# Nested conditional passes, a later split of expert 1 on VectorE, and an earlier wait for the pads in an attention, mixer and expert kernel

### What does this kernel compute?

```
# attention with a decaying state, for each of 2 x 8 heads, 768 steps, head size 48
state = alpha[t][:, None] * state + outer(k[t], v[t]);  y[t] = q[t] @ state
# mixer on x (2, 768, 384)
h = relu(x^T @ w_tok1) @ w_tok2;  u = x + h^T
x = u + relu(u @ w_ch1) @ w_ch2
# 8 experts; each token takes one
logits = x @ w_gate;  local = sigmoid(x @ w_local)
e[s] = argmax(logits[s]) if s == 0 or local[s] < 0.5 else e[s - 1]
out[s] = softmax(logits[s])[e[s]] * (relu(x[s] @ w1[e[s]]) @ w2[e[s]])
```

### Which lines change?

Four engines' conditional passes are nested: each condition is entered inside the one before and all are left at the end. VectorE first waits for the last chunk's scatters to have landed; it then does pieces 0 to 2 of expert 1, the low parts of expert 0's transposed rows, and pieces 3 to 5. GpSimd's wait for the pads (rows written to DRAM at the start of the second batch's attention) stands ahead of the last attention chunk instead of ahead of the first scatter.

```diff
 # SyncE; ScalarE, VectorE and TensorE alike
-            for o in range(N_OVER):
-                q = E + o
-                e = sp.value_load(over_i[0:1, o:o + 1], min_val=0, max_val=E)
-                with sp.If(e < E):
+            with ExitStack() as used:
+                for o in range(N_OVER):
+                    q = E + o
+                    e = sp.value_load(over_i[0:1, o:o + 1], min_val=0, max_val=E)
+                    used.enter_context(sp.If(e < E))
 ...
 # GpSimd
                 if s[0] == "C":
                     n = s[1]
+                    if n == NU - 1:
+                        pool.wait_ge(pads_out, 16 * 2 * E)
 ...
                 if s[0] == "M":
                     ch = s[1]
-                    if ch == 0:
-                        pool.wait_ge(pads_out, 16 * 2 * E)
 ...
 # VectorE
-            for c in range(0, 6):
+            dve.wait_ge(rows_out[NCH - 1], 16 * RT)
+            for c in range(0, 3):
                 split_piece(1, c)
             for h in range(2):
                 transposed(0, h)
+            for c in range(3, 6):
+                split_piece(1, c)
```

More of the change, by code:

```diff
@@ L805, in _ @@
             act.wait_ge(plan_ok, 4)
[L806 to L809, removed]
+            with ExitStack() as used:
+                for o in range(N_OVER):
+                    q = E + o
+                    e = act.value_load(over_i[0:1, o:o + 1], min_val=0, max_val=E)
+                    used.enter_context(act.If(e < E))
                     act.wait_ge(over_in, 32 * (o + 1))
@@ L1064, in _ @@
                 finish(q, 1)
[L1066 to L1069, removed]
+            with ExitStack() as used:
+                for o in range(N_OVER):
+                    q = E + o
+                    e = dve.value_load(over_i[0:1, o:o + 1], min_val=0, max_val=E)
+                    used.enter_context(dve.If(e < E))
                     for c in range(N_SPLIT):
@@ L1339, in _ @@
                 down(q, 1)
-            for o in range(N_OVER):
-                e = pe.value_load(over_i[0:1, o:o + 1], min_val=0, max_val=E)
-                with pe.If(e < E):
+            with ExitStack() as used:
+                for o in range(N_OVER):
+                    e = pe.value_load(over_i[0:1, o:o + 1], min_val=0, max_val=E)
+                    used.enter_context(pe.If(e < E))
                     x_transpose(E + o)
```

### What did one profiled run look like?

One profiled execution on the slowest core, in us unless ns is written; L12 is line 12 of the kernel. 1 busy time (PEld: TensorE's weight loads), 2 busy tenths in 40 slices (PEclk: granted clock), 3 DMA queues, 4 the chain that ended last, 5 costly groups with the idle time before them and its releaser, 6 DMA issues.

```text
span 478.9 us, 7748 instructions
## 1 busy us (share of the span) xinstructions
PE 444.4 (93%) x3046; PEld 430.9 (90%) x3046; DVE 272.0 (57%) x529; ACT 159.9 (33%) x315; POOL 79.2 (17%) x94
## 2 busy tenths in 40 slices
PE   4999899999999999998999999769999999999990
PEld 4998889999999899998999999548999999999990
DVE  7888553664846542463755556534385595595520
ACT  2223253132331112441253331511174474465310
POOL 2014220020220002003040100340011111121100
PEclk9999999999999999998999999887999999999996
DMA  9999215908063008701313016130627568551000
GB/s 148 198 255 174 53 49 168 214 18 165 3 148 100 0 1 330 295 3 51 99 51 99 1 18 247 50 110 7 213 96 232 202 219 263 188 189 59 30 17 20
DMA packets 76138, 57.27 MB, mean 120 GB/s; under 512 B 52402, under 2 KB 71630, under 8 KB 76096
## 3 DMA queue, kind: packets, MB, share of 16 engines
q1 hardware_dynamic: 72000, 48.80, 38.7%
q0 software_dynamic: 1792, 4.73, 2.6%
q10 hardware_dynamic: 2304, 3.16, 2.3%
HBM read 48.79 MB, written 8.68 MB: 120 GB/s over the span
## 4 chain that ended last, share of the span: by engine, by line
PE 81%; DVE 6%; DMA 4%; issue 3%; POOL 2%; ACT 1%; SPq 1%; POOLq 0%; ACTq 0%; DVEq 0%
PE bank L1094 21%; PE bank L1096 21%; PE bank L1095 21%; PE bank L1162 3%; PE bank L1111 3%; PE bank L1131 2%; PE bank L1158 2%; PE bank L1147 2%; PE bank L1249 1%; PE bank L1206 1%; PE bank L1298 1%; DMA sorted_rows<-vrow,idx_rows 1%; DMA qb<-in_q 1%; PE bank L1123 1%; POOL sorted_rows L644 1%
## 5 line engine op out<-in xcount | busy, mean ns | idle before, releaser
L933 DVE SCALAR_TENSOR_TENSOR hc_lo<-bank,hc_hi 128x384 fp32r<-128x384 f32 x48 | 26.6, 556 | 49.5 <-ACT hc_hi L733 49.5
L733 ACT ACTIVATE hc_hi<-bank 128x384 fp32r<-128x384 f32 x48 | 23.5, 491 | 90.3 <-PE bank L1096 89.6
L1094 PE MATMUL bank<-hc_hi,wc_hi 128*128 128x384 f32 x144 | 49.9, 346 | 2.2 <-ACT vrow L738 2.2
L1094 PE MATMUL bank<-ut_hi,wc_hi 128*128 128x384 f32 x144 | 49.5, 344 | 1.0 <-DVE vt L942 1.0
L1095 PE MATMUL bank<-hc_lo,wc_hi 128*128 128x384 f32 x144 | 49.0, 341 | 0.0
L1096 PE MATMUL bank<-hc_hi,wc_lo 128*128 128x384 f32 x144 | 48.9, 340 | 0.0
L1096 PE MATMUL bank<-ut_hi,wc_lo 128*128 128x384 f32 x144 | 48.3, 336 | 0.0
L1095 PE MATMUL bank<-ut_lo,wc_hi 128*128 128x384 f32 x144 | 48.3, 335 | 0.0
L942 DVE TENSOR_TENSOR vt<-bank,vt 128x384 f32<-128x384 f32 x48 | 25.9, 555 | 31.5 <-PE bank L1096 31.3
L774 ACT ACTIVATE hT_hi<-bank 128x512 fp32r<-128x512 f32 x32 | 19.1, 598 | 71.1 <-PE bank L1096 70.8
L1028 DVE SCALAR_TENSOR_TENSOR hT_lo<-bank,hT_hi 128x512 fp32r<-128x512 f32 x32 | 22.1, 691 | 28.5 <-ACT hT_hi L774 28.5
(11 more groups left out here) (181 smaller groups left out, 1149.9 us busy)
## 6 DMA issues: line engine op xcount, KB each, us to landing
raw_expert<-in_moe_w SPq DMA_DIRECT2D x16, 1536.0 KB, 7.6
route_sb<-in_moe_w_ch SPq DMA_DIRECT2D x10, 576.0 KB, 5.2
raw_late<-in_moe_w_ch SPq DMA_DIRECT2D x6, 576.0 KB, 4.7
sorted_rows<-yrow SPq DMA_DIRECT2D x16, 193.0 KB, 4.3
xg<-sorted_rows ACTq DMA_DIRECT2D x16, 193.0 KB, 3.7
ab<-in_alpha SPq DMA_DIRECT2D x12, 192.0 KB, 5.5
kb<-in_k SPq DMA_DIRECT2D x12, 192.0 KB, 5.1
qb<-in_q SPq DMA_DIRECT2D x12, 192.0 KB, 5.1
```

What stands on the lines that cost most here:

```text
L733: a.activation(hc[0][:, s[3], :], src[:, 0:TW], ACT.Relu).then_inc(mix_hi, 1)
L933: ins = d.scalar_tensor_tensor(lo, src, 0.0, hi.bitcast(F32), ALU.max, ALU.subtract)
L1094: mm(dst, left[0], right[0], start=start, stop=False)
```

### What were the times without the change?

| | before |
|---|---|
| median of 3 runs | 483.55 us |
| profiled execution, its own time | 480.72 us |
| its span | 478.9 us |
| TensorE matmul busy | 444.4 us (93%) |
| VectorE busy | 272.0 us (57%) |
| ScalarE busy | 159.9 us (33%) |
| GpSimd busy | 79.2 us (17%) |
| chain that ended last | TensorE 81%, VectorE 6%, DMA 4% |

### What happened to the run time?

The kernel now needs 2.7% less time.

The kernel after takes 467.80 us, the median of 4 runs (466.51 to 472.33), against 482.73 us for the kernel before beside it: a ratio of 0.9725 with a 95% interval of 0.9665 to 0.9785. It is faster, by more than twice what was predicted. The same kernel's executions differ by 6 to 9 us with how often TensorE's clock falls, so stretches of the traces, and not totals alone, carry what follows.

The account below looks back on a forecast made before the run. The chain of waits was taken to pass through GpSimd's long scatter before the experts. Gains of 3.4 + 1.1 + 1.5 = 6.0 us against about 482 gave 476.3 us, 8 times in 10 between 471.5 and 480.5.

Parts of the forecast that it names:

- The wait for the pads is long satisfied and should cost or save nothing: GpSimd's wait for the pads, moved ahead of the last attention chunk: already satisfied, so 0 us gained or lost.
- The end: After the last output scatter: nesting VectorE's five conditionals might save several us, or nothing if something else ends it; 1.5 us taken.
- The scatter: Hand-over from routing to experts: VectorE's splits hold back GpSimd's second last-chunk scatter, with about 3.4 us on the path.
- The clock: TensorE's first up projection: earlier rows nearly close the idle gap before half speed; half of 2.3 us counted, 1.1 us.
- The prediction's way to a slower kernel: Splits delay VectorE's transposed parts at expert 0's start by 3.7 us, longer jumps cost 2 us: about 485 us.

### Why was the prediction wrong?

The direction was right and the size was not: 476.3 us was predicted (471.5 to 480.5), and the kernel took 467.8. The gain has three main causes. The first is an instruction fetch of GpSimd's that moved off the path (3.9 us), shown by doing the same alone and by undoing it. The second is a scatter freed from VectorE's splits (4.3 us), shown by undoing half of it, with the clock that this saved (1.7 us, read from the traces and not varied alone). The third is TensorE's jumps at the end (4.0 us), shown by undoing them alone.

**"The wait for the pads is long satisfied and should cost or save nothing" is the step that failed.** The prediction left that term at nothing and didn't ask what stood between the rows and the first scatter. As a wait it costs next to nothing; its place does. In the kernel before, GpSimd began its first scatter 3.25 us after the rows were ready, with an 8 KB instruction fetch inside that gap. The new place of the wait makes GpSimd's program one instruction longer (176 in the trace for 175), since it takes an instruction more there and frees none where it stood, and the fetch then starts at 164 us, while GpSimd waits for other work. With an idle wait added to the kernel before and the pads' wait left alone, the fetch moved to the same place, the gap fell to 0.9 us, 3.7 of the 3.9 us were gained up to the next chunk's scatters and the kernel took 477.51 us against 480.91. With the pads' wait put back in the kernel after, fetch and gap (3.08 us) returned, the way to the next chunk's scatters grew by 3.6 us, and the median rose from 469.51 to 473.91 us (473.44 without its longest execution). The gap reached the end through ScalarE, whose next copy needs the scattered buffer: TensorE sat idle for 2.20 us, and 3.4 us at a clock of 0.50 (1.2 of 2.4 GHz) followed, 1.7 us lost; the two make the 3.9 us. That the fetch is GpSimd's is inferred from its moving with GpSimd's program; its queue (14) also starts a fetch at 205 us, in both kernels. The Trainium skill ("Runtime: NRT & Kernel Launch", Instruction fetch mechanics) says that an engine fetches its program ahead in blocks, with the cost of a block's border mostly hidden. The trace disagrees here, with the 3.25 us, of which 0.9 stayed when the fetch moved. I read this as a border that fell right behind a wait that ended on the critical path; the trace shows the fetch and not the border.

**The end was mis-sized: 1.5 us was taken, and 4.0 came.** The prediction named VectorE's conditionals and hedged between them and an ending that nesting can't move. It was TensorE: with its five passes alone put back one behind the other, the stretch from the last output scatter to the end was 9.6 us, as before (9.65), and with those of VectorE, ScalarE and SyncE put back it was 5.7, as after (5.63). The view of DMA queues of the kernel before had it to be read: behind TensorE's last matmul at 467.1 us a 16 KB fetch starts in each of the stretches 469 to 470, 472 to 473 and 475 to 477 us:

```profile
q8 instruction: 1, 0.02, 5.8%
...
q8 instruction: 1, 0.02, 8.7%
...
q8 instruction: 1, 0.02, 4.2%
```

I read these as the skipped passes: jumps to code that has to be fetched, some 3 us apart, where nested conditions need one jump. The gain is less than three such fetches, presumably since another ending, 5.6 us behind the scatter's start, is then reached. The same section of the Trainium skill states that a taken branch to a block not held waits for its fetch. This trace agrees, with fetches some 3 us apart on an engine that has no work left.

**The scatter was read rightly.** The prediction took it that GpSimd's scatter of the last chunk waits for VectorE's splits of the next expert's weights. It does: six splits (3.68 us) beside it made one scatter take 4.42 us instead of 0.96, three splits (1.88 us) 2.61 us, and none 0.96. The term was 3.4 us, and the last scatter indeed began 3.5 us sooner after the rows. Up to the first up projection 4.3 us came, since the transposes of the gathered rows, at the full clock, were also done sooner: it took 2.14 us from the first of them to the up projection, and 2.96 before. The Trainium skill ("GPSIMD Engine Reference", Specifications) says that GpSimd shares its interfaces to SBUF with VectorE, with contention when VectorE's instruction has two SBUF inputs; the split has two, and the trace agrees, with 4.42 us beside six splits and 0.96 alone.

**The clock was half counted.** The prediction took 1.1 us. The loss that it had read in the kernel before was 2.3 us, a first up projection at a clock of 0.50 until 329.5 us, and it took half of that as gain. Without the long scatter TensorE waited 0.83 us for the gathered rows instead of 4.29, and ran the up projection at 1.00. From the first up projection to the last output scatter 1.7 us were gained. With three splits beside the scatters the wait was 2.64 us and the clock fell for 3.4 us, between the two.

The prediction's way to a slower kernel, splits that get into the path of VectorE's work on the transposed rows, didn't come: VectorE had finished the first three splits before the gathered rows came, and the other three ran beside the up projection.

### What carries over to other kernels?

For a gap of some microseconds that the chain of waits calls "issue", look at the instruction queues in the view of DMAs: a fetch inside the gap suggests that the program's layout, and not the work, sets the time, and here one instruction more moved it. Skipped conditional blocks in a row can cost a fetch each, as TensorE's did here, so nest them where an unused one implies that the rest are unused. When an engine's operation takes several times its usual length, compare the excess with what a neighbour did in that time, and keep the neighbour's postponable work out of the stretch on the path.

### What did the runs show of the hardware that was not expected?

With an instruction fetch of 8 KB behind a wait, GpSimd began its next work 3.1 to 3.3 us late; with the fetch moved away and the waits left alone, 0.9 us late, so some 2.3 us go with the fetch. Its trace shows several waits held by one instruction, so that moving a single wait made the program an instruction longer (176 for 175). GpSimd's scatter stands still for nearly the whole of VectorE's splits beside it: 3.46 us longer for 3.68 us of splits, 1.65 for 1.88. An idle time of TensorE of 2.2 us was followed by 3.4 us at half the clock, so that such a wait cost nearly twice its length. What sets the 5.6 us that are left behind the last output scatter was not tried; in the kernel after, one more 8 KB fetch starts at 462.6 us, 2.1 us ahead of the end, as a jump of GpSimd's behind the scatter's landing would have it.
